# Chunks of tokens turned by VectorE and carried through DRAM, in place of a turn by TensorE

### Which function is being tuned?

```python
def reference(x, weight_gen, moe_w_in, moe_w_out, moe2_w_in, moe2_w_out):
    # x: (2, 4096, 192), weight_gen: (2, 4096, 8, 7), w_in: (192, 2048), w_out: (2048, 192)
    w = softmax(weight_gen)                       # over the 7 taps
    a = sum over k of w[b, s, h, k] * x_pad[b, s + k, h, :]   # causal window, 8 heads of 24
    y = a.reshape(8192, 192)
    h = y @ moe_w_in;   y = (h * cos(h)) @ moe_w_out
    h = y @ moe2_w_in;  return maximum(0.01 * h, h) @ moe2_w_out
```

### What was edited?

From chunk 2 on (14 of the 16), VectorE turns the window sums in blocks of 32x32 into `prods[:, 1]`, right after the last of them. SyncE writes them by four DMAs to a scratch in DRAM, waits for those, and reads them back by two DMAs with the columns of x on partitions, into `x_raw_a` and a view of `result`. ScalarE and VectorE split from there, in step 16 where it was step 15; ScalarE waits for each of the two reads by itself. The 16 identity matmuls of these chunks and their step are gone. The window sums end in step 11 where they ended in step 12. The order of tokens within a chunk changes, and with it the views in which results are left, turned and stored.

```diff
+    x_columns = nc.dram_tensor("x_columns", (2, dim, N), FP32, kind="Internal").ap()
     def kind(i, step):
-        if step == (FIRST_INPUT_STEP if i == 0 else INPUT_STEP):
-            return "input" if i <= C - 2 else None
+        if i == 0 and step == FIRST_INPUT_STEP:
+            return "input"
...
+        x_raw_a = sb("x_raw_a", [P, N])
...
-        ATT_AT = [0] * 7 + [2, 1, 1, 2, 2, 3]
+        ATT_AT = [0] * 7 + [2, 3, 1, 2, 3]
...
+        PUTS = 16 * P // BLOCK
+        x_raw_b = result[:, :, :].rearrange("p t d -> p (t d)")[0:DB, 0:N]
...
+            def move_input(c):
+                columns = x_columns[c % 2]
+                sp.wait_ge(x_turned, c - 1)
+                for k in range(P // BLOCK):
+                    sp.dma_start(columns[:, k * P:(k + 1) * P].rearrange("(n d) t -> d n t", d=BLOCK),
+                                 prods[k * BLOCK:(k + 1) * BLOCK, 1, :].rearrange("d (n t) -> d n t", t=P))\
+                        .then_inc(x_put, 16)
+                sp.wait_ge(x_put, PUTS * (c - 1))
+                if c > 2:
+                    sp.wait_ge(x1_ready, 2 * c)
+                sp.dma_start(x_raw_a[:, :], columns[0:DA, :]).then_inc(x_moved[0], 16)
+                sp.dma_start(x_raw_b, columns[DA:dim, :]).then_inc(x_moved[1], 16)
...
-            for i in range(3, C - 2):
+            for i in range(2, C - 1):
+                move_input(i + 1)
                 store(i - 2)
-                load_x(i + 2)
+                if i + 2 < C:
+                    load_x(i + 2)
...
             def split_high(i, step, chunk):
+                if chunk >= 2:
+                    act.wait_ge(x_moved[0], 16 * (chunk - 1))
+                    nc.scalar.activation(x1_a_hi[:, :], x_raw_a[:, :], ACT.Copy).then_inc(x1_hi, 1)
+                    act.wait_ge(x_moved[1], 16 * (chunk - 1))
+                    nc.scalar.activation(x1_b[0:DB, :], x_raw_b, ACT.Copy).then_inc(x1_hi, 1)
...
-                if step == INPUT_STEP - 1 and input_splits(i, INPUT_STEP):
+                if step == INPUT_STEP and input_splits(i, INPUT_STEP):
                     split_high(i, INPUT_STEP, i + 1)
...
+                if chunk >= 2:
+                    dve.wait_ge(x1_hi, chunk * 2 + 1)
+                    nc.vector.tensor_tensor(x1_a_lo[:, :], x_raw_a[:, :], x1_a_hi[:, :].bitcast(FP32),
+                                            ALU.subtract).then_inc(x1_ready, 1)
+                    dve.wait_ge(x1_hi, chunk * 2 + 2)
+                    nc.vector.tensor_tensor(x1_b[DB:P, :], x_raw_b, x1_b[0:DB, :].bitcast(FP32),
+                                            ALU.subtract).then_inc(x1_ready, 1)
+                    return
...
+            def turn_input(c):
+                dve.wait_ge(att, (c + 1) * ATT_STEPS)
+                nc.vector.transpose(prods[:, 1, :],
+                                    prods[:, 0, :].rearrange("p (j d r) -> p d j r", j=J, r=BLOCK))\
+                    .then_inc(x_turned, 1)
...
                     for _ in range(spread[step] if spread and step < len(spread) else 0):
                         todo.pop(0)()
+                        if not todo:
+                            turn_input(i + 1)
...
-            def rest_of_iteration(i, q):
-                after = UNITS[q] + 1
-                if after == INPUT_STEP and kind(i, after) == "input":
-                    both_products(i, q, i, q - LAG, lambda: wait_for_input(i, INPUT_STEP))
-                    transpose_input(slots[INPUT_STEP % SLOTS])
-                else:
-                    both_products(i, q, i, q - LAG)
```

More of the change, by code:

```diff
@@ L94, in input_splits @@
             return step == FIRST_INPUT_SPLIT
-        return kind(i, step) == "input"
+        return step == INPUT_STEP and i <= C - 2
     def first_out(i, step):
@@ L269, in window_attention_two_ffn @@
         turned = sem("turned")
+        x_turned = sem("x_turned")
+        x_put = sem("x_put")
+        x_moved = [sem(f"x_{n}_moved") for n in ("a", "b")]
         result_ready = sem("result_ready")
         stored = sem("stored")
-        ATT_AT = [0] * 7 + [2, 1, 1, 2, 2, 3]
+        ATT_AT = [0] * 7 + [2, 3, 1, 2, 3]
         ATT_DVE, ATT_POOL, ATT_END = 2, 8, 5
@@ L332, in wait_for_chunk @@
                     engine.wait_ge(att, done)
-                    engine.wait_ge(filled, fills(c - 2, INPUT_STEP) if c > 1 else 1)
+                    if c <= 2:
+                        engine.wait_ge(filled, fills(0, INPUT_STEP) if c == 2 else 1)
+                    else:
+                        engine.wait_ge(x_put, PUTS * (c - 2))
             def wait_for_halo():
@@ L459, in result_of, with of_blocks @@
             return gate[:, q % 2, :]
+        PUTS = 16 * P // BLOCK
+        x_raw_b = result[:, :, :].rearrange("p t d -> p (t d)")[0:DB, 0:N]
+        def of_blocks(t):
+            return t.rearrange("p (k j t) -> p k j t", j=J, t=BLOCK)
         STORES = J * dim // BLOCK
@@ L530, in store @@
                         sp.dma_start(to[:, j, :, d:d + BLOCK],
-                                     turned_a[d:d + BLOCK, j * P:(j + 1) * P]
-                                     .rearrange("t (k d) -> t k d", d=BLOCK)).then_inc(stored, 16)
+                                     of_blocks(turned_a[d:d + BLOCK, :])[:, :, j, :])\
+                            .then_inc(stored, 16)
                 sp.wait_ge(turned, 2 * c + 2)
@@ L537, in store @@
                         sp.dma_start(to[:, j, :, DA + d:DA + d + BLOCK],
-                                     turned_b[s:s + BLOCK, j % 2 * P:(j % 2 + 1) * P]
-                                     .rearrange("t (k d) -> t k d", d=BLOCK)).then_inc(stored, 16)
+                                     turned_b[s:s + BLOCK, :]
+                                     .rearrange("t (k j d) -> t k j d", j=2, d=BLOCK)[:, :, j % 2, :])\
+                            .then_inc(stored, 16)
             def store_last():
@@ L548, in _ @@
             load_gen(4)
+            move_input(2)
             load_x(3)
-            store(0)
-            load_x(4)
-            for i in range(3, C - 2):
+            for i in range(2, C - 1):
+                move_input(i + 1)
                 store(i - 2)
-                load_x(i + 2)
-            for c in range(C - 4, C - 1):
+                if i + 2 < C:
+                    load_x(i + 2)
+            for c in range(C - 3, C - 1):
                 store(c)
@@ L691, in split_high @@
             def split_high(i, step, chunk):
[L693 to L698, removed]
+                if chunk >= 2:
[3 more added lines that the diff above has]
+                    nc.scalar.activation(x1_b[0:DB, :], x_raw_b, ACT.Copy).then_inc(x1_hi, 1)
+                else:
+                    act.wait_ge(filled, fills(i, step))
+                    slot = slots[step % SLOTS]
+                    nc.scalar.activation(halves(x1_a_hi[:, :]), slot[:, :, 0:N // 2], ACT.Copy)\
+                        .then_inc(x1_hi, 1)
+                    nc.scalar.activation(halves(x1_b[0:DB, :]), slot[0:DB, :, N // 2:N], ACT.Copy)\
+                        .then_inc(x1_hi, 1)
                 if chunk <= 2:
@@ L710, in leave_res_a @@
                     act.wait_ge(turned, 2 * (i - 1) - 1)
[L712 to L715, removed]
+                to, sums = res_a[:, :], acc_a[:, :]
+                if i == LAST:
+                    to, sums = to.rearrange("p (j k t) -> p k j t", j=J, t=BLOCK), of_blocks(sums)
+                nc.scalar.activation(to, sums, ACT.Copy).then_inc(acc_a_out, 1)
             def move_result(i, step):
@@ L901, in leave_res_b @@
                 fold_b(phase)
-                parts = [t.rearrange("p (k h j r) -> p h j k r", k=2, h=2, j=2)
-                         for t in (acc_b[0:DB, :], fold[:, :])]
+                last = phase == second_phase(LAST)
                 for h in range(2):
-                    ins = nc.vector.tensor_tensor(
-                        res_b[h * DB:(h + 1) * DB, :].rearrange("p (j k r) -> p j k r", j=2, k=2),
-                        parts[0][:, h], parts[1][:, h], ALU.add)
-                ins.then_inc(acc_b_out, 1)
+                    to = res_b[h * DB:(h + 1) * DB, :]
+                    to = to.rearrange("p (j k t) -> p k j t", j=2, t=BLOCK) if last else \
+                        to.rearrange("p (k j t) -> p k j t", j=2, t=BLOCK)
+                    parts = [of_blocks(t)[:, :, 2 * h:2 * h + 2, :] for t in (acc_b[0:DB, :], fold[:, :])]
+                    ins = nc.vector.tensor_tensor(to, *parts, ALU.add)
+                ins.then_inc(acc_b_out, 1)
+            def turn_input(c):
[3 more added lines that the diff above has]
+                    .then_inc(x_turned, 1)
             def turn_result(i):
@@ L1051, in transpose_input, with columns @@
             def transpose_input(slot):
+                def columns(t):
+                    return t.rearrange("p (h j t) -> p j h t", j=J, t=BLOCK)
                 for j in range(J):
@@ L1055, in transpose_input @@
```

(14 more changed lines are left out.)

### What does the profiler show before the change?

How to read it: one execution, slowest core, us unless ns; L and a number is a source line. 1 busy time by engine, 2 the same in 40 slices (tenths; PEclk the granted TensorE clock), 3 DMA queues, 4 the chain that set the end, 5 groups by cost and what they waited for, 6 DMA issues and landing times.

```text
span 1153.6 us, 23282 instructions
## 1 busy us (share of the span) xinstructions
PE 1137.1 (99%) x9990; PEld 939.9 (81%) x9990; DVE 917.8 (80%) x897; ACT 724.0 (63%) x774; POOL 86.0 (7%) x80
## 2 busy tenths in 40 slices
PE   7899999999999999999999999999999999999998
PEld 5778888888888888888888888888888888888876
DVE  8998898878889788797887869878797787978433
ACT  6666674766657676574755757566575655757553
POOL 5860000000000000000000000000000000000000
PEclk9999999999999999999999999999999999999999
DMA  9670100101001010100101001010100101000001
GB/s 262 196 129 1 35 2 11 40 1 50 1 15 36 1 49 1 49 1 8 43 1 49 1 13 38 1 49 2 38 13 4 46 1 49 1 9 7 1 15 28
DMA packets 70334, 37.41 MB, mean 32 GB/s; under 512 B 56796, under 2 KB 66394, under 8 KB 69848
## 3 DMA queue, kind: packets, MB, share of 16 engines
q1 hardware_dynamic: 65784, 30.68, 10.3%
q0 software_dynamic: 4448, 5.24, 2.6%
HBM read 29.61 MB, written 6.29 MB: 31 GB/s over the span
## 4 chain that ended last, share of the span: by engine, by line
PE 94%; DVE 1%; issue 0%; ACT 0%; ACTq 0%
PE slot L1124 44%; PE acc_a L1124 29%; PE acc_b L1124 19%; DVE g_lo L870 0%; PE slot L1056 0%; PE acc_b L1097 0%; PE slot L1060 0%; PE acc_a L1090 0%; DVE gate L951 0%; PE acc_b L1098 0%; PE acc_a L1089 0%; PE acc_a L1088 0%; DVE gate L977 0%; DVE prods L377 0%; DVE fold L891 0%
## 5 line engine op out<-in xcount | busy, mean ns | idle before, releaser
L1124 PE MATMUL acc_a<-g_hi,out_hi_lo 64*128 64x512 f32 x2000 | 696.6, 388 | 0.0
L870 DVE TENSOR_TENSOR g_lo<-gate,g_hi 128x1024 fp32r<-128x1024 f32 x252 | 310.6, 1233 | 111.7 <-ACT g_hi L683 111.1
L1124 PEld LDWEIGHTS acc_a<-g_hi,out_hi_lo 64*128 64x128 f32 x2000 | 367.8, 184 | 37.4 <-issue 0.5
L1124 PE MATMUL acc_b<-g_hi,out_hi_lo 64*128 64x512 f32 x1000 | 388.5, 389 | 4.3 <-DVE g_lo L870 2.8
L1124 PE MATMUL acc_b<-g_lo,out_hi_lo 64*128 64x512 f32 x1000 | 386.6, 387 | 0.0
L1124 PE MATMUL acc_a<-g_lo,out_hi_lo 64*128 64x512 f32 x1000 | 386.6, 387 | 0.0
L683 ACT ACTIVATE g_hi<-gate 128x1024 fp32r<-128x1024 f32 x252 | 267.1, 1060 | 103.5 <-PE acc_b L1124 81.8
L1124 PE MATMUL slot<-x_a_hi,in_a_lo 64*128 64x512 f32 x1024 | 298.1, 391 | 1.8 <-DVE g_lo L870 1.4
L1124 PE MATMUL slot<-x_b,in_b_hi 64*128 64x512 f32 x1024 | 296.0, 387 | 0.2 <-DVE x_b L884 0.2
L1124 PE MATMUL slot<-x_a_lo,in_a_hi 64*128 64x512 f32 x1024 | 295.8, 387 | 0.0
L1124 PE MATMUL slot<-x_a_hi,in_a_hi 64*128 64x512 f32 x1024 | 295.7, 386 | 0.0
(11 more groups left out here) (104 smaller groups left out, 1032.0 us busy)
## 6 DMA issues: line engine op xcount, KB each, us to landing
x_win<-in_x SPq DMA_DIRECT2D x14, 960.0 KB, 4.8
out<-turned_a SPq DMA_DIRECT2D x240, 16.0 KB, 1.5
out<-turned_b SPq DMA_DIRECT2D x120, 16.0 KB, 1.5
out_raw<-in_moe_w_out SPq DMA_DIRECT2D x3, 512.0 KB, 8.4
out_hi_lo<-in_moe_w_out POOLq DMA_DIRECT2D x2, 768.0 KB, 10.8
out_hi_lo<-in_moe_w_out POOLq DMA_DIRECT2D x1, 1536.0 KB, 14.2
taps_w<-in_weight_gen SPq DMA_DIRECT2D x2, 560.0 KB, 9.4
in_a_raw<-in_moe_w_in SPq DMA_DIRECT2D x1, 1024.0 KB, 5.2
```

Source lines behind the costliest of these rows:

```text
L870: nc.vector.tensor_tensor(g_lo[:, q % 2, :], result_of(i - b, q), g_hi[:, q % 2, :].bitcast(FP32), ALU.subtract)\
L1124: return nc.tensor.matmul(to, w[rows, :], x[rows, :], start=start, stop=stop)
```

### How long did it take before?

| what | value |
|---|---|
| time, median of 3 (lowest to highest) | 1157.86 us (1157.37 to 1158.52) |
| the profiled execution: its time, its span | 1155.77 us, 1153.6 us |
| granted TensorE clock, share of full speed | 0.999 |
| TensorE busy with matmuls | 1137.1 us, 99% of the span |
| VectorE busy | 917.8 us, 80% |
| ScalarE busy | 724.0 us, 63% |
| chain of waits that ended last | 94% on TensorE |
| DMA, mean over the span | 32 GB/s |

### Did it help?

The kernel now needs 0.53% less time.

The changed kernel took 1150.75 us (median of five runs, 1149.96 to 1152.41) against 1157.37 us of the kernel before in the same five rounds. The ratio is 0.9947, 95% interval 0.9933 to 0.9962: about 6 us faster.

A forecast was written before the change was run, and what follows sets the result against it. TensorE was taken to bound the kernel, busy 99% of the span; 14 turns of 0.52 us leave its stream, 7.3 us in all, giving 1150.6 us, 8 times in 10 between 1148.0 and 1157.0.

The forecast's parts named there:

- TensorE's own time for the turn: In TensorE's stream, where the next fill's first and second matmul pairs stand: a turn costs 0.52 us, fourteen make 7.3 us.
- The passage through DRAM: Beside TensorE, from VectorE's transpose through SyncE's DMAs to the split: ends near 546 to 547, TensorE wants it from 547.78.
- The strongest way to the other side: DRAM way 2 us longer, TensorE waits 1 us or more per chunk: about 1165 us; slower by over 0.2% had chance 0.15.
- has idle time in these steps: VectorE around step 11: room for the added transpose of 768 columns, about 1.06 us, ending near 537.3.
- the three units: Step 11's subtraction chain on VectorE: slips by about 1.2 us, which its lead of three units covers.

### Why was the prediction right, and where it was off?

- **What was forecast:** 1150.6 us, on the ground that TensorE sets the pace and loses 14 turns of 0.52 us, 7.3 us in all. The kernel took 1150.75 us, from 1157.37 us.
- **The main cause is TensorE's own time for the turn.** An iteration is measured by its period, from ScalarE's copy of `acc_a` to `mid_a` to the next such copy. Taking the 16 identity matmuls of each of 14 chunks off TensorE shortened the undisturbed iteration (one without softmax work of VectorE and ScalarE) from 69.70 to 69.16 us. Put back with nobody reading their result and all the rest of the change in place, they brought 69.67 us and 1159.24 us; with 14 of the 16 left out of the kernel before and every wait kept, the iteration took 69.26 us and the run 1151.08 us. The rival, that the gain came from waits or a PSUM slot set free, is out. The term was read from the starts of the matmuls around the turn, 0.52 us, and not from the records of its matmuls, which overlap; it measured 0.54 us.
- **The passage through DRAM was sized rightly.** For the iteration that the prediction worked out, it put the transpose's end near 537.3, the landing of the writes near 541 and the split's end at 546 to 547. The trace has 536.56, 540.26 and 546.57. The transpose took 0.98 us against an estimate of 1.06. The reads took 2.9 to 3.0 us from issue to landing where 2.4 were taken, from a row of a store; the transpose's earlier end made up for it. The Trainium skill's page "DMA: Bandwidth & Descriptors" gives, in its section "Anatomy of one DMA — SWDGE (gpsimd) path", a fixed cost of about 2.0 us for a DMA on GpSimd's path, most of it the confirmation that the last byte has landed. The DMAs here are issued by SyncE, and no run splits their time; from issue to landing they took 1.5 us for a store of 16 KB, 2.0 us for a write of 96 KB and 2.9 us for a read of 256 KB.
- **The strongest way to the other side was real, but dearer in the forecast than in the runs, and it was not taken.** It was that a passage 2 us longer would make TensorE wait 1 us or more in each chunk, for about 1165 us. With the window sums ended one step later, which starts the transpose 3.8 us later, the undisturbed period became 2.0 us longer and the kernel took 1187.66 us, 2.7% more than before. So an undisturbed iteration takes in about 1.8 us of delay, and 2 us more would have cost some 0.2 us in each (both estimates from these two numbers). In one chunk of the changed kernel the reads were issued 1.8 us later than usual, and the period shows nothing of it.
- **The step that failed is that VectorE "has idle time in these steps" and that the three units by which TensorE's second product lags cover the slip of step 11's subtraction.** It holds in eleven of the fourteen iterations. In iterations 1, 3 and 5 VectorE and ScalarE also do the softmax of later chunks, and with the window sums packed into steps 7 to 11 TensorE waited for them: 1.43 us once for `mid_b`, and 0.40 and 0.35 us for `g_lo` of step 11, the subtraction that slipped. These three iterations took 210.49 us together, 0.74 us more than before, instead of 1.6 us less. The packing is not the whole of it: with 14 of the 16 matmuls left out of the kernel before, where the window sums end in step 12, iterations 3 and 5 gained nothing either. The saving was read from one iteration in the middle of the run and multiplied by 14. With the late softmax out of both kernels the 14 periods differ by 8.1 us, with it by 5.5 us.
- **That the time came within 0.2 us of the forecast is luck.** The term of 0.52 us was 0.02 us too small, 0.3 us over 14 turns, and the three iterations took back 2.4 us, so the two misses do not cancel. In the profiled executions the saving is 5.1 us, in the medians of five runs 6.6 us, where 7.3 us were forecast. The forecast starts from 1157.86 us, the kernel before then took 1157.37 us, and the five times of the changed kernel lie between 1149.96 and 1152.41 us. What the runs bear out is the mechanism and a saving of 4.4 to 7.8 us, the interval of the ratio.
- **What stays open** is a better order for those three iterations: moving one operation from step 8 to step 9 took the wait for `mid_b` away, brought new waits for `g_lo` and made the sum of the 14 periods 1.76 us longer than in the changed kernel.

### What carries over to other kernels?

Where TensorE is the bound, even a half-microsecond of layout work in its stream is worth moving to engines with idle time, if the longer way round can be started early enough: read the cost from the starts of the neighbours, and the room from the time at which TensorE wants the result. The Trainium skill's page "VectorE: DVE Perf Modes" advises, in its rules for kernel authors, TensorE for a full 128x128 turn where PSUM will do as target; here that was the dearer way for a chunk, 0.54 us of the engine that bounds against 0.98 us of one that mostly has room, plus six DMAs off the path. Before multiplying a saving by the number of iterations, look for those that carry extra work: what is gained on the bounding engine is gained only where it does not wait for another.

### What did the runs show of the hardware that was not expected?

TensorE's granted clock differed between two executions in a stretch in which the kernels do the same. Ahead of 73.6 us TensorE stood 1.80 us in the profile of the changed kernel and 1.77 us in that of the kernel with one window-sum operation moved from step 8 to step 9, in both cases waiting for `g_lo` in instructions that the move does not touch. The kernel before stood 1.77 us there too, and its clock stayed at 1.00. The stretch behind it, 73 to 77 us, first in the changed kernel, then in the other (the columns are the stretch, its length, busy time and instructions of PE, PEld, DVE, ACT and POOL, the granted clock, DMA share, GB/s):

```profile
73.00:77.00 4.00, 3.41 (x30) 2.81 (x32) 4.00 (x4) 2.29 (x4) 3.49 (x4) 1.00 0.01 2
```

```profile
73.00:77.00 4.00, 3.42 (x18) 2.67 (x20) 4.00 (x4) 2.20 (x3) 3.70 (x4) 0.60 0.01 2
```

In the second the mean granted clock is 0.60: for most of the stretch TensorE had 1.2 GHz instead of 2.4, pairs of matmuls came every 0.42 us instead of 0.23, and 18 instead of 30 matmuls started. The time from ScalarE's first copy of `acc_a` to `mid_a` to its second, which holds this stretch, was 40.53 us against 38.98 us, so the fall cost 1.55 us. It was 40.54 us with the turn put back on TensorE and with the window sums ending in step 12, and 38.93 to 38.98 us in all other profiles. Why the clock fell in three of them and not in the others, the runs do not show. The 1.55 us are a quarter of what the change gained and come from the start of the kernel, which is one more reason to compare periods in the middle of the run and not single totals.
